# Keys of four units by step: VectorE block turns and small transfers in the place of TensorE transposes

## The diff under test

For units 6 to 9 `keys_by_step` and `keys` return at once. VectorE's new `turn` transposes each 32x32 block of `k_in` into `rkp` (a buffer that units from 6 on no longer use), block by block in its place. SyncE's new `shuffle_keys` then puts the blocks in place in `k_tok` by 16 transfers for a unit, one for each pair of a 32-partition source band and a 32-step target band, each over the four head pairs. `add_state` waits for all 16. In SyncE's list the transfers of unit b stand between `load_v(a + 2)` and `give_output(a)`, those of unit a + 2 between `choose(s + 1)` and `load_unit(b + 2)`.

```diff
+        TURNED = range(BY_TOKEN, NU - N)
...
+            def shuffle_keys(un):
+
+                n, j = TURNED.index(un), states(un)
+                sp.wait_ge(turn_done, n + 1)
+                sp.wait_ge(u_mm, j - 1)
+                for i in range(4):
+                    for t in range(4):
+                        rows_, steps_ = slice(32 * i, 32 * (i + 1)), slice(32 * t, 32 * (t + 1))
+                        sp.dma_start(k_tok[steps_, j % 2, :, rows_], blocks(rkp[rows_, un % 2])[:, :, steps_]).then_inc(
+                            ktok_in[n], 16)
...
                 if a + 2 < NU:
                     load_unit(a + 2)
                     load_v(a + 2)
+                if turned(b):
+                    shuffle_keys(b)
                 give_output(a)
                 give_output(b)
                 choose(s + 1)
+                if turned(a + 2):
+                    shuffle_keys(a + 2)
                 if s == 0:
                     given(sp, 1)
                 if b + 2 < NU:
...
             def keys_by_step(un):
-                if not carried(un):
+                if not carried(un) or turned(un):
                     return
...
                 elif s:
-                    pe.wait_ge(ktok_done, states(N * s + 1))
+                    pe.wait_ge(ktok_done, by_tensor(states(N * s + 1)))
+                    pe.wait_ge(flag_done, s)
...
-                pe.wait_ge(ktok_done, states(un + 1))
+                if turned(un):
+                    pe.wait_ge(ktok_in[TURNED.index(un)], 16 * 16)
+                else:
+                    pe.wait_ge(ktok_done, states(un + 1))
...
             def keys(un):
-                if not carried(un):
+                if not carried(un) or turned(un):
                     return
...
-                    dve.wait_ge(kt_mm, states(un - 1))
+                    dve.wait_ge(kt_mm, by_tensor(states(un - 1)))
+                    if turned(un - 2):
+                        dve.wait_ge(turn_done, TURNED.index(un - 2) + 1)
...
+            def turn(un):
+
+                if not turned(un):
+                    return
+                dve.wait_ge(kin_done, un + 1)
+                dve.wait_ge(c_mm, BY_TOKEN - 2 + un % 2 + 1)
+                if turned(un - 2):
+                    dve.wait_ge(ktok_in[TURNED.index(un - 2)], 16 * 16)
+                dve.transpose(rkp[:, un % 2], k_in[:, un % 2]).then_inc(turn_done, 1)
...
                     add_on(b)
+                    turn(a + 2)
                     own_weights(a + 2)
...
                     scan(b + 2)
+                    turn(b + 2)
...
                     carry_on(b)
+                    turn(a + 2)
...
                     if b + 2 < NU:
                         scan(b + 2)
+                        turn(b + 2)
```

More of the change, by code:

```diff
@@ L345, in build @@
             "bonus_done", "ktok_done", "att_done", "main_done", "y_done"))
+        turn_done, ktok_in = sem("turn_done"), [sem(f"ktok_in{i}") for i in range(NU - N - BY_TOKEN)]
         z_done, state_done, x_in, total_done = sem("z_done"), sem("state_done"), sem("x_in"), sem("total_done")
@@ L421, in build, with turned, by_tensor @@
         BY_SCALAR = [(N * s + 1, 1) for s in (1, 2)]
+        TURNED = range(BY_TOKEN, NU - N)
+        def turned(un):
+            return un in TURNED
+        def by_tensor(n):
+            return min(n, BY_TOKEN)
         def late(un):
@@ L1288, in _ @@
             pe.wait_ge(state_done, states(NU))
-            pe.wait_ge(ktok_done, states(NU))
+            pe.wait_ge(ktok_done, by_tensor(states(NU)))
             pe.wait_ge(bonus_done, BY_TOKEN)
```

## What the kernel has to compute

```python
for t in range(S):
    cur = np.einsum('bhd,bhe->bhde', u[None] * kt, vt)
    y[:, :, t] = np.einsum('bhd,bhde->bhe', rt, state + cur)
    state = wt[:, :, :, None] * state + np.einsum('bhd,bhe->bhde', kt, vt)
...
k = np.maximum(xk @ w_k, 0.0)
v = k * k @ w_v
r = 1.0 / (1.0 + np.exp(-(xr @ w_r)))
```

## Where the time went without the edit

| what | value |
|---|---|
| median of 3 runs | 303.06 us |
| the profiled execution's own time | 302.18 us |
| its span in the profile | 300.5 us |
| TensorE (PE) busy | 295.3 us, 98% |
| VectorE (DVE) busy | 245.0 us, 82% |
| ScalarE (ACT) busy | 165.9 us, 55% |
| GpSimd (POOL) busy | 100.5 us, 33% |
| PE's share of the chain that ended last | 92% |

### Its profile

One profiled execution on the slowest core, in us unless ns is written; L12 is line 12 of the kernel. 1 busy time (PEld: TensorE's weight loads), 2 busy tenths in 40 slices (PEclk: granted clock), 3 DMA queues, 4 the chain that ended last, 5 costly groups with the idle time before them and its releaser, 6 DMA issues.

```text
span 300.5 us, 7446 instructions
## 1 busy us (share of the span) xinstructions
PE 295.3 (98%) x2872; PEld 278.0 (93%) x2872; DVE 245.0 (82%) x416; ACT 165.9 (55%) x342; POOL 100.5 (33%) x90
## 2 busy tenths in 40 slices
PE   7999999999999999999999999999999999999996
PEld 3689899999999999999999998889999999999995
DVE  5989999997899898987465999999995889986222
ACT  7379887844778367467758996323783423212000
POOL 7450250047057206802510732645000335444000
PEclk9999999999999999999999999999999999999999
DMA  7999208200920560060059106100000035200222
GB/s 242 396 410 395 88 17 317 89 9 9 343 85 7 174 258 9 5 215 2 9 157 379 51 3 272 44 0 0 1 2 1 0 107 196 120 0 26 107 90 94
DMA packets 12794, 35.54 MB, mean 118 GB/s; under 512 B 1296, under 2 KB 7632, under 8 KB 11216
## 3 DMA queue, kind: packets, MB, share of 16 engines
q1 hardware_dynamic: 12336, 34.56, 30.8%
q10 hardware_dynamic: 416, 0.45, 0.5%
HBM read 29.79 MB, written 4.72 MB: 115 GB/s over the span
## 4 chain that ended last, share of the span: by engine, by line
PE 92%; DVE 4%; issue 1%; ACT 1%; DVEq 0%; ACTq 0%
PE dense L1074 35%; PE dense L467 5%; PE dense L466 5%; PE dense L465 5%; PE ps L466 3%; PE ps L465 3%; PE ps L467 3%; PE dense L1158 3%; PE dense L461 3%; PE puy L466 3%; PE puy L467 3%; PE puy L465 3%; PE ps L913 2%; PE puy L1023 2%; PE puy L999 2%; PE pkt L465 2%
## 5 line engine op out<-in xcount | busy, mean ns | idle before, releaser
L821 POOL TENSOR_TENSOR k_l<-sq,k_h 128x512 fp32r<-128x512 f32 x22 | 32.6, 1493 | 28.9 <-ACT sq L1488 26.3
L1074 PE MATMUL dense<-xkr_h,wk_h 128*128 128x256 f32 x144 | 38.5, 289 | 0.0
L1074 PE MATMUL dense<-xkr_h,wk_l 128*128 128x256 f32 x144 | 36.0, 283 | 0.0
L866 POOL TENSOR_TENSOR gated_l<-gu,gated_h 128x384 fp32r<-128x384 f32 x16 | 20.0, 1260 | 46.5 <-ACT gated_h L1617 46.5
L1074 PE MATMUL dense<-k_h,wv_h 128*128 128x256 f32 x120 | 31.8, 291 | 0.0
L1074 PE MATMUL dense<-k_h,wv_l 128*128 128x256 f32 x120 | 30.8, 282 | 0.0
L1074 PE MATMUL dense<-xkr_l,wk_h 128*128 128x256 f32 x144 | 30.3, 283 | 0.0
L1074 PEld LDWEIGHTS dense<-xkr_h,wk_h 128*128 128x128 f32 x144 | 27.5, 191 | 0.3
L1617 ACT CAST gated_h<-gu 128x384 fp32r<-128x384 f32 x16 | 8.2, 514 | 33.5 <-DVE gu L2110 33.5
L1074 PEld LDWEIGHTS dense<-xkr_h,wk_l 128*128 128x128 f32 x144 | 26.7, 192 | 0.0
L1436 ACT ACTIVATE xf<-X,par 128x256 f32<-128x256 f32 x36 | 17.5, 504 | 15.5 <-DMA X<-y 14.6
(11 more groups left out here) (291 smaller groups left out, 924.5 us busy)
## 6 DMA issues: line engine op xcount, KB each, us to landing
inw<-in_units SPq DMA_DIRECT2D x6, 1154.5 KB, 6.9
vb<-in_vT SPq DMA_DIRECT2D x12, 384.0 KB, 8.4
inw<-in_units SPq DMA_DIRECT2D x4, 1026.5 KB, 9.8
x_aside<-x SPq DMA_DIRECT2D x1, 2304.0 KB, 6.9
x<-x_aside SPq DMA_DIRECT2D x1, 2304.0 KB, 8.6
out_y<-y_out SPq DMA_DIRECT2D x12, 192.0 KB, 1.9
wsg_rawA<-in_wsgT SPq DMA_DIRECT2D x3, 576.0 KB, 6.7
wk_raw<-in_moe_w_k SPq DMA_DIRECT2D x3, 512.0 KB, 10.3
```

What stands on the lines that cost most here:

```text
L821: pool.tensor_tensor(k2_l[:, 2 * n:2 * n + 2], sq[:, j % 2].rearrange("p (g t) -> p g t", g=2), k2_h[:, 2 * n:2 * n + 2], ALU.subtract).th ...
L866: pool.tensor_tensor(gated_l[b, x][:, cols], gu[b, x][:, cols], gated_h[b, x][:, cols], ALU.subtract).then_inc(gl_done, 1)
L1074: return pe.matmul(pm[bk][:, n * T:(n + 1) * T], weight[:, t, cols], inputs[:, t], start=first, stop=last, skip_group_check=True)
```

## Measured

The kernel now needs 7.4% more time.

The changed kernel takes 324.91 us (median of four runs, 324.1 to 326.36) beside 302.96 us for the kernel before on the same chip: a ratio of 1.0737, 95% interval 1.0713 to 1.0761, or 22.0 us more. The span of the profiled execution grows by the same amount, from 300.5 to 322.5 us.

The account below looks back on a forecast made before the run. TensorE, waiting for nothing between 55 and 150 us, was taken as the bound. Terms 7 + 5 + 3 - 1.8 gave about 13 us lost, raised to 16 for longer issue: 319 us, range 308 to 327.

Parts of the forecast that it names:

- The removed transposes give 1.8 us: TensorE's chain: four transposes of a unit take 0.44 us, so dropping them for four units gives back 1.8 us.
- The turn on VectorE costs about 0.7 us and fits its slack: VectorE's list: the turn, priced like other instructions over 128x512 at about 0.7 us each, fits the engine's slack.
- The queue pays 0.35 to 0.57 us for a transfer, 5.6 to 9.2 us for sixteen: SyncE's in-order queue: issue takes 352 to 572 ns a transfer, so a unit's sixteen hold it 5.6 to 9.2 us.
- Late loads cost 7 and 5 us: Loads of units 7 and 9, behind sixteen transfers each: TensorE stalls 5 to 9 us, then about 4 to 6 us.
- Waiting for the turned keys costs 3 us, on units 7 and 9: `add_state` of units 7 and 9: transfers come only after a late scan, so some 1 to 2 us wait each.
- middle terms: Middles of the estimated stalls and waits, less the transposes: 7 + 5 + 3 - 1.8, about 13 us lost.
- The way to the other side: SyncE's queue: transfers issue in about 0.1 us, loads slip under 2 us, time 301.3 us; chance of faster 0.07.

## Review

### Why the prediction was right

The forecast was 319 us, between 308 and 327; measured were 324.91 us, against 302.96 us before. The main cause is the one it named: 16 small transfers for each unit hold SyncE's in-order queue for 10.3 us or more, the load of the next unit waits behind them, and TensorE, which had no slack at all, stands still. The load of unit 7 went out at 85.28 us in place of 74.98 us, VectorE waited 8.83 us for it, and TensorE 6.9 us for the scores of unit 7 and 6.6 us for those of unit 9: 13.5 of the 22 us in waits alone, and its work at half clock right after them cost 4.3 to 4.8 us more.

Point by point:

- *The removed transposes give 1.8 us.* Right. With the turns kept and the transfers left out the kernel took 300.82 us, 1.84 us under before.
- *The turn on VectorE costs about 0.7 us and fits its slack.* Right. It takes 0.70 us, and with the transfers left out TensorE waited for nothing.
- *The queue pays 0.35 to 0.57 us for a transfer, 5.6 to 9.2 us for sixteen.* Too little. A transfer took 0.60 us and sixteen 10.3 to 11 us, with 0.04 us between them. The larger of the two prices read from the trace before, that of another small transfer from tile to tile, was the one to take: with only a quarter of the bytes in each the price was still 0.59 us.
- *Late loads cost 7 and 5 us.* Right in kind, the second a little low: 6.9 and 6.6 us, 13.5 us for the two. With only units 6 and 8 turned, whose transfers stand ahead of the loads, the kernel lost 18.7 us, and the two waits were 13.3 us; with only units 7 and 9 turned the loads were on time and those waits were gone.
- *Waiting for the turned keys costs 3 us, on units 7 and 9.* Near for these two, which waited 2.1 and 1.6 us, but unit 6, left out of the sum, waited 1.8 us: 5.5 us in all. With only units 7 and 9 turned they waited 6.0 us together, where TensorE asked for them about 9 and 10.5 us after the end of the turn and the queue needed over 11 us to issue them.
- *The sum had no other term.* What it lacked besides unit 6 is TensorE's clock. During the two long waits the granted clock fell from 1.00 to 0.50, that is from 2.4 to 1.2 GHz, and it stayed low for about four to five microseconds of work after each. That cost 4.8 us, worked out from the granted clock in stretches of 2 us, or 4.3 us, by setting the same work before and after side by side. The Trainium skill, on the page "TensorE: Matmul & The Clock Gate", section "What's actually happening", describes these two levels and that an idle TensorE is given the lower; the trace agrees, with 0.50 from 90 to 98 us.

The forecast took 13 us from its middle terms and leaned to 16. The terms that it named measured 13.5 + 3.7 - 1.8 = 15.4 us. The other 6 to 7 us, the keys of unit 6 and the clock, had no term in it: that the time still lies inside the range is owed to the range's width, and is in that part luck. The way to the other side, transfers that issue in 0.1 us each, did not come about: none of the 64 took less than 0.59 us.

The Trainium skill says, on the page "DMA: Bandwidth & Descriptors", section "Issuing engines are not separate DMA queues", that the time a sequencer takes to initiate a DMA "is usually small relative to the DMA itself". Here it was not: 0.60 us of issue beside 1.8 us from issue to landing, and sixteen issues in a row took longer than the 5.4 us in which the 1,026 KB load behind them landed and released VectorE.

### What to carry to other kernels

Count the transfers that a change adds to a queue, not their bytes (shown here for 4 and 16 KB), and price them by the issue time of the most similar transfer in the trace; then look at what stands behind them in that queue and how much room it had. What is saved on a busy engine is lost many times over when the replacement delays that engine's own input: here 1.8 us were saved and almost 24 us lost. Where a TensorE that never waited is made to wait for several microseconds, look at its granted clock afterwards and add what that costs to the wait itself.

### What the runs showed of the hardware that was not expected

The issue time of these transfers hardly depended on their size: 601 ns for 16 KB in 128 pieces of 128 bytes, 590 ns for 4 KB in 32 pieces, against a median of 352 ns for the loads of a megabyte from memory. What sets the 0.6 us was not looked for further.

The clock followed the waits unevenly: after waits of 6.9 and 6.6 us TensorE worked for a while at 0.50, and after one of 3.8 us, with only units 7 and 9 turned, the mean of the 4 us that began 0.9 us after it was 0.61. In the 2 us that held most of a wait of 2.1 us the granted clock stayed at 1.00, and so it did in the 2 us after it; but with only units 7 and 9 turned the mean of the 4 us in which a wait of 2.2 us ended was 0.80, and that of the next 4 us 0.77. So in these runs the length of a wait did not by itself tell whether the clock would fall.
